# Two feature steps at a time in the last stage of an attention and gated-MLP kernel

## What was changed

The loop of the last stage goes two steps at a time: two gated products (G and G + 1), then one output product over both steps of the pair before. Each of the banks 0 to 5 gets six matmuls in a row, not three. The gated buffers hg_h and hg_l are four deep and no longer three; to make room, cbuf moves onto the space of uT1. The waits on these buffers are counted in pairs.

```diff
--- before.py
+++ after.py
@@ -90,12 +90,12 @@
              ("ks", [128, 2, NB], fp32)],
             [("W_h", [128, FC, FF], f32r), ("W_l", [128, FC, FF], f32r)])
 
-        wi_h, wi_l, *ws_most, hbuf, cbuf, hg_h, hg_l = overlay(
+        wi_h, wi_l, *ws_most, hbuf, hg_h, hg_l = overlay(
             "space_in",
             [("wi_h", [128, KC, F], f32r), ("wi_l", [128, KC, F], f32r)],
             [(f"wsT_{x}{c}", [128, S], f32r) for c in range(SC6 - 1) for x in "hl"],
-            [("hbuf", [128, 2, S + 2], fp32), ("cbuf", [128, 2, S], fp32),
-             ("hg_h", [128, 3, S], f32r), ("hg_l", [128, 3, S], f32r)])
+            [("hbuf", [128, 2, S + 2], fp32),
+             ("hg_h", [128, 4, S], f32r), ("hg_l", [128, 4, S], f32r)])
         (x0_h, x0_l, x1_h, x1_l, vn1_h, vn1_l, ws_h5, ws_l5, obuf, b_bc, pbuf, _, vraw1) = overlay(
             "space_x",
             [("x0_h", [128, KC, S], f32r), ("x0_l", [128, KC, S], f32r),
@@ -121,7 +121,8 @@
              ("g1_h", [128, FC, S], f32r), ("g1_l", [128, FC, S], f32r)],
             [("at_g0", [128, FC, S], fp32), ("gm0", [128, FC, S], fp32),
              ("at_g1", [128, FC, S], fp32), ("gm1", [128, FC, S], fp32)])
-        uT1, wi_most = overlay("space_u", [("uT1", [128, FC, S], fp32)], [("wi_most", [128, KC - 1, F], fp32)])
+        uT1, wi_most, cbuf = overlay("space_u", [("uT1", [128, FC, S], fp32)], [("wi_most", [128, KC - 1, F], fp32)],
+                                     [("cbuf", [128, 2, S], fp32)])
         wsT_h, wsT_l = ws_most[0::2] + [ws_h5], ws_most[1::2] + [ws_l5]
         x_h, x_l = [x0_h, x1_h], [x0_l, x1_l]
         vn_h, vn_l, vraw = [vn0_h, vn1_h], [vn0_l, vn1_l], [vraw0, vraw1]
@@ -256,10 +257,10 @@
             return wi_most[:, c, :] if c < KC - 1 else wi_last[:, :]
 
         def gate_out_wait(eng, G):
-            if G % GC == GC - 1:
+            if G % GC >= GC - 2:
                 eng.wait_ge(s5_done, (G // GC + 1) * SC6)
             else:
-                eng.wait_ge(s5_step, G + 1 - G // GC)
+                eng.wait_ge(s5_step, G // 2 + 1 - G // GC)
 
         block = ctx.enter_context(nc.Block())
 
@@ -735,12 +736,12 @@
                 vv.tensor_tensor(out=pbuf[:, :], in0=hbuf[:, G % 2, 1:S + 1], in1=cbuf[:, G % 2, :],
                                  op=ALU.mult).then_inc(hg_ready, 1)
                 dve.wait_ge(hg_ready, G + 1)
-                if G >= 3:
-                    gate_out_wait(dve, G - 3)
-                vv.tensor_copy(hg_h[:, G % 3, :], pbuf[:, :]).then_inc(hgh_ready, 1)
+                if G >= 4:
+                    gate_out_wait(dve, G - 4)
+                vv.tensor_copy(hg_h[:, G % 4, :], pbuf[:, :]).then_inc(hgh_ready, 1)
                 dve.wait_ge(hgh_ready, G + 1)
-                vv.tensor_tensor(out=hg_l[:, G % 3, :], in0=pbuf[:, :],
-                                 in1=hg_h[:, G % 3, :].bitcast(fp32), op=ALU.subtract).then_inc(hgl_ready, 1)
+                vv.tensor_tensor(out=hg_l[:, G % 4, :], in0=pbuf[:, :],
+                                 in1=hg_h[:, G % 4, :].bitcast(fp32), op=ALU.subtract).then_inc(hgl_ready, 1)
                 if G == GC + 1:
                     out_copy(0)
             out_copy(1)
@@ -920,28 +921,30 @@
                           [lambda c: g_h[b][:, c, tok], lambda c: g_l[b][:, c, tok]]).then_inc(s4_done, 1)
 
             def gate_out(G):
+
                 b, gc = divmod(G, GC)
-                pe.wait_ge(hgl_ready, G + 1)
+                pe.wait_ge(hgl_ready, G + 2)
                 if G == 0:
                     pe.wait_ge(biased, B * 2 * FC)
-                if b == 0 and gc % 2 == 0:
+                if b == 0:
                     pe.wait_ge(wo2_split, gc // 2 + 1)
                 for m in range(SC6):
                     if gc == 0 and b == 1:
                         pe.wait_ge(*((o_act, m // 2 + 1) if m % 2 == 0 else (o_dve, m // 2 + 1)))
                     tok = slice(m * 128, (m + 1) * 128)
-                    ins = three(bank[m][:, :], [gc],
-                                [lambda c: hg_h[:, G % 3, tok], lambda c: hg_l[:, G % 3, tok]],
+                    ins = three(bank[m][:, :], [gc, gc + 1],
+                                [lambda c: hg_h[:, (b * GC + c) % 4, tok], lambda c: hg_l[:, (b * GC + c) % 4, tok]],
                                 [lambda c: wo2_h[:, c, :], lambda c: wo2_l[:, c, :]],
-                                start=(gc == 0), stop=(gc == GC - 1))
-                    if gc == GC - 1:
+                                start=(gc == 0), stop=(gc == GC - 2))
+                    if gc == GC - 2:
                         ins.then_inc(s5_done, 1)
                     elif m == SC6 - 1:
                         ins.then_inc(s5_step, 1)
 
-            for G in range(B * GC + 2):
+            for G in range(0, B * GC + 2, 2):
                 if G < B * GC:
                     gate_in(G)
+                    gate_in(G + 1)
                 if G >= 2:
                     gate_out(G - 2)
 
```

## The computation

```python
def _moe2_ref(x, w_in, conv_w, w_out):            # x is the output of the first block
    h = np.maximum(x @ w_in, 0.0)                 # (2, 768, 1024)
    hp = np.concatenate([zeros, h, zeros], axis=1)  # one row of padding at either end of the sequence
    conv_out = sum(conv_w[k] * hp[:, k:k + 768, :] for k in range(3))
    gate = 1.0 / (1.0 + np.exp(-conv_out))
    return h * gate @ w_out                       # (2, 768, 512)
```

## Where the time went without the edit

| what | value |
|---|---|
| device time, median of 3 runs | 345.72 us (344.24 to 347.16) |
| the profiled execution: its span | 344.0 us |
| TensorE (PE) busy | 334.8 us, 97% |
| VectorE (DVE) busy | 211.6 us, 62% |
| ScalarE (ACT) busy | 123.3 us, 36% |
| chain that ended last | PE 87%, DMA 10% |

### Profiler output for the unedited kernel

One profiled execution on the slowest core, in us unless ns is written; L12 is line 12 of the kernel. 1 busy time (PEld: TensorE's weight loads), 2 busy tenths in 40 slices (PEclk: granted clock), 3 DMA queues, 4 the chain that ended last, 5 costly groups with the idle time before them and its releaser, 6 DMA issues.

```text
span 344.0 us, 7123 instructions
## 1 busy us (share of the span) xinstructions
PE 334.8 (97%) x2886; PEld 301.1 (88%) x2886; DVE 211.6 (62%) x503; ACT 123.3 (36%) x364; POOL 117.5 (34%) x130
## 2 busy tenths in 40 slices
PE   6899899999999999999999999999999999999995
PEld 6787788789998899889999999999999999999984
DVE  5688686352149960663447975787666667755552
ACT  3678788655241332541111124212222233222212
POOL 7568697756449999100007900000000000000000
PEclk9999999999999999999999999999999999999999
DMA  7777887100404200371002000000000004000004
GB/s 250 202 241 232 257 252 243 56 2 3 124 0 115 85 0 2 99 216 54 0 0 52 11 2 1 0 2 0 0 2 0 0 32 152 0 2 0 1 2 184
DMA packets 9026, 24.72 MB, mean 72 GB/s; under 512 B 1185, under 2 KB 1185, under 8 KB 8993
## 3 DMA queue, kind: packets, MB, share of 16 engines
q1 hardware_dynamic: 8992, 24.26, 22.8%
HBM read 21.11 MB, written 3.15 MB: 71 GB/s over the span
## 4 chain that ended last, share of the span: by engine, by line
PE 87%; DMA 10%; SPq 1%; DVE 0%; issue 0%; DVEq 0%
PE bank L807 27%; PE bank L809 26%; PE bank L808 26%; DMA qT<-in_q 4%; PE bank L799 3%; DMA kT<-in_k 3%; DMA vw<-in_vw 3%; PE bank L786 2%; PE bank L766 2%; PE bank L857 1%; PE bank L776 1%; DMA out<-obuf 1%; PE bank L860 0%; SPq L282 0%; DVE obuf L710 0%; SPq L271 0%
## 5 line engine op out<-in xcount | busy, mean ns | idle before, releaser
L809 PE MATMUL bank<-g_h,W_l 128*128 128x384 f32 x128 | 43.0, 336 | 0.0
L808 PE MATMUL bank<-g_l,W_h 128*128 128x384 f32 x128 | 42.9, 336 | 0.0
L807 PE MATMUL bank<-g_h,W_h 128*128 128x384 f32 x128 | 42.9, 335 | 0.0
L513 ACT ACTIVATE P<-P,nmax 128x120 f32<-128x120 f32 x96 | 36.7, 384 | 15.0 <-DVE nmax L642 15.0
L809 PE MATMUL bank<-wo_h,hg_l 128*128 128x512 f32 x96 | 38.0, 396 | 0.0
L808 PE MATMUL bank<-wo_l,hg_h 128*128 128x512 f32 x96 | 38.0, 396 | 0.0
L807 PE MATMUL bank<-wo_h,hg_h 128*128 128x512 f32 x96 | 37.9, 395 | 0.0
L809 PE MATMUL bank<-wsT_h,vn_l 128*128 128x384 f32 x96 | 32.1, 334 | 0.0
L807 PE MATMUL bank<-wsT_h,vn_h 128*128 128x384 f32 x96 | 32.1, 334 | 0.0
L808 PE MATMUL bank<-wsT_l,vn_h 128*128 128x384 f32 x96 | 32.1, 334 | 0.0
L570 ACT ACTIVATE cbuf<-cbuf 128x768 f32<-128x768 f32 x16 | 13.5, 846 | 49.5 <-DVE cbuf L724 49.5
(11 more groups left out here) (111 smaller groups left out, 791.6 us busy)
## 6 DMA issues: line engine op xcount, KB each, us to landing
vw<-in_vw SPq DMA_DIRECT2D x16, 288.0 KB, 4.4
kT<-in_k SPq DMA_DIRECT2D x8, 384.0 KB, 5.5
qT<-in_q SPq DMA_DIRECT2D x8, 384.0 KB, 4.0
out<-obuf SPq DMA_DIRECT2D x12, 256.0 KB, 2.4
stage<-in_wsT SPq DMA_DIRECT2D x6, 384.0 KB, 3.1
stage<-in_w SPq DMA_DIRECT2D x4, 512.0 KB, 3.7
stage<-in_wo SPq DMA_DIRECT2D x4, 512.0 KB, 3.6
wi_most<-in_w_in SPq DMA_DIRECT2D x3, 512.0 KB, 5.9
```

The costliest lines, as they stand in the source:

```text
L513: a.activation(P[:, i % NP_, j, :], P[:, i % NP_, j, :], ACT.Exp, bias=nmax[:, c:c + 1], scale=-1.0, accum_out=rsum[:, c, 0:1]).then_inc(e ...
L807: t_.matmul(dst, lhs[0](c), rhs[0](c), start=first, stop=False)
L808: t_.matmul(dst, lhs[0](c), rhs[1](c), start=False, stop=False)
L809: ins = t_.matmul(dst, lhs[1](c), rhs[0](c), start=False, stop=last)
```

## On the chip

The edit cost 1.6% of the run time.

| | before | after |
|---|---|---|
| device time, median of 4 runs | 344.98 us (343.86 to 347.16) | 350.53 us (349.17 to 352.97) |
| profiled execution, its span | 344.01 us | 351.15 us |
| from the first ReLU of the last stage to the last copy of VectorE | 209.57 to 340.34: 130.77 us | 210.17 to 347.94: 137.77 us |
| from the start of that copy to the end | 3.67 us | 3.21 us |

The ratio of the times is 1.0165, 95% interval 1.0112 to 1.0218: slower by 5.5 us. For the kernel after, the profiled execution is one of the four timed ones and the slowest of them (352.97 us), so the traces differ by more than the medians, 7.1 us. Of that, 0.6 us lies ahead of the last stage (the first ReLU starts at 210.17, not 209.57), where the two kernels do the same. In the last stage 7.0 us are lost and at the very end 0.5 us won.

A forecast was written before the change was run, and what follows sets the result against it. TensorE, busy without a gap at clock 1.00, was taken to bound the kernel where the change acts. Sum: 345.7 + 3.8 (start gap) + 0.4 (end wait) - 0.1 (tail) = 349.8 us, range 347.4 to 352.2.

The forecast's parts named there:

- The gap: Start of last stage: TensorE idles from 218.56 to about 222.35 before the fourth gated product, awaiting ScalarE's ReLU; +3.8 us.
- The clock behind the gap: After the idle time at the stage's start: TensorE could be granted a lower clock, adding to the loss; no size given.
- The wait at the end: Before the last output product: VectorE needs about 12.9 us where TensorE's work leaves 12.5 us; +0.4 us.
- The tail: After the last copy: unchanged within 0.1 us, as that copy waits for TensorE, not a store; -0.1 us in the sum.
- The steady state: Middle of last stage: VectorE needs 12.2 us for two steps against 16.7 us of TensorE work; no wait, no gain.
- the strongest case for the other side: Output products: bank changes have a hidden TensorE cost, 0.04 us saved at each of 96; about 345 us; no separate chance.

## Review

### Why the prediction of 349.8 us was right, and where its terms were off

The forecast was slower by 4.1 us, by a wait at the start of the stage that the old order had hidden. It came out at 350.53 us, inside the range of 347.4 to 352.2, and 5.5 us slower than before. The mechanism was right; the absolute number is nearer than the loss is. The forecast added to 345.7 us, the median of three executions of the kernel before, while with a fourth one the median is 344.98 us. That 0.7 us is luck.

**The main cause.** At the start of the last stage the fourth gated product now follows the third without the first output product between them. TensorE then needs a bank that ScalarE has yet to empty, and ScalarE does so only behind a sigmoid that waits for VectorE. TensorE stands idle for 3.8 us, and in the profiled execution runs the next product at the low clock, 6.95 us in place of 4.16. With the old order put back at the start alone, and pairs everywhere else, the kernel took 344.74 us, a ratio to before of 0.9983 [0.995, 1.0015]: no loss is left.

**The gap, forecast 3.8 us: right.** The trace after has 3.8 us, and it was found by putting the new order of TensorE on the old starts of ScalarE's rows. It doesn't depend on how many matmuls a bank gets: with the same order of steps but three matmuls in a row per bank in place of six, the gap is 3.8 us too and the kernel took 350.17 us.

**The clock behind the gap, named but not in the sum: the term that was missing.** The forecast said that an idle TensorE could be granted a lower clock, but the kernel before had no idle time of TensorE in this stage and a granted clock of 1.00, so the sum took it as nothing. The trace after has 2.8 us. With the gap filled with spare matmuls the granted clock stayed at 1.00 and the stage was 2.7 us shorter. It is not a constant: the kernel with three matmuls in a row per bank had the same gap and lost 1.7 us to the clock, and with half of the gap filled the 1.7 us of idling that were left cost no clock in the trace. The other terms add up to 3.7 us, which leaves 1.8 us of the median's 5.5 for the clock, an estimate; the profiled execution, with 2.8 us of clock and 0.6 us more ahead of the stage, lost 7.1. How the clock behaved in the executions that were not profiled isn't shown.

**The wait at the end, forecast 0.4 us: right in kind, a little too small.** VectorE needs 6.10 us per step, as the forecast had it. But the last output product started 0.5 us late, and its first matmul took a step of 0.33 us where the others take 0.23, which wasn't in the sum: 0.6 us in all. With the last output product in pieces, so that VectorE had time, the stage became 0.6 us shorter.

**The tail, forecast unchanged within 0.1 us: wrong.** The forecast looked at the last copy alone, which waits for TensorE in both kernels. It left out that the stores behind the copies share the queue: with copies 1.4 us apart and not 0.7, a store lands in 2.0 us (median) in place of 2.5, and the time from the last copy to the end falls from 3.67 to 3.21 us. The kernel with three matmuls in a row per bank, copies 0.7 us apart again, kept 3.67 us; the seven in which the last banks get six in a row have 3.20 to 3.22.

**The steady state, forecast without gain or loss: right to 0.1 us.** Twelve steps take 100.43 us in pairs and 100.55 us before. They take 100.44 us with three matmuls in a row per bank as well, so the little that is won comes from the order. It sits in the gated products (8.34 to 8.35 us for two, where two single ones take 8.36); the output products keep 0.233 us per matmul in all three kernels. So the strongest case for the other side, that a bank change costs TensorE something, falls. It was also priced too high: at 0.04 us for each of 96 changes, while pairs remove only 48 of the 96. The four buffers and the moved one cost nothing (345.42 us with them alone, ratio 1.0001).

So the loss came out 1.4 us above the forecast of 4.1. Some 1.8 us of clock (in the median; 2.8 in the trace) and 0.2 us of end wait were missing, and about 0.6 us of gain was not credited (tail 0.5, pairs and last copy 0.2, against the 0.1 in the sum).

**Another repair, and what it taught.** Moving the ReLU of G = 2 ahead of the sigmoid of G = 1 took the gap away, yet left the kernel at 346.94 us, because a wait of 1.7 us for VectorE's second step stood behind the first. The best version has the old order at the start, pairs after it and the last output product in pieces: in the traces 0.65 us less than before in stage and tail, in device time a ratio of 0.998 [0.9949, 1.0011], which doesn't prove a gain.

### What to carry to other kernels

Here, grouping work in pairs on a saturated engine was decided by the start and the end of the loop, not by the steady state. So lay the new order over the old start times of the other engines step by step, and look behind each wait that you find, since the next one may stand right there. A new idle gap in a TensorE stream costs its length plus what the clock loses behind it: the gap of 3.8 us cost 1.7 to 2.8 us more in the traces. It can be avoided by beginning with single steps and ending in pieces, which cost nothing here. At the end of a kernel, finishing the output banks further apart spreads the stores: 0.5 us here. And to price a wait, compare starts with the step between matmuls: the view of waits had 0.3 us at the end where 0.6 us were lost.

### What the runs showed of the hardware that I had not expected

The clock did not fall at the same moment: with the kernel after it was low already at the end of the 3.8 us gap (0.50 from 222 on, steps of 0.32 us from 223.44 to 228.56), with three matmuls in a row per bank TensorE ran at full pace for more than 1 us first and slowed only then (granted clock 0.50 to 0.55 from 223.5 to 227). An idle time of 1.7 us, in the traces of two kernels (half of the gap filled; the ReLU of G = 2 moved forward), was followed by a granted clock of 1.00. Of spare work, 21 matmuls whose result nobody reads were enough to keep the clock up, which made the stage 2.7 us shorter in the trace (device times 348.40 against 350.53 us, with intervals that overlap) without starting the next product any earlier.
